# Slots of 240 rows, a first slot turned by one-hot products, and a first head in halves

## The edit

- A slot has 240 rows in two halves of 120 lanes, where it had 256 in halves of 128; the up-projection's moving tiles have 240 columns. There can be six further slots, where there could be five; they run by a branch, only if an expert has more than 240 rows.
- The first slot's rows are loaded when ten of the twelve tiles are scattered. The rows of the last two tiles are added in PSUM by products of their high and low parts with a tile of ones and zeros (row by place); only their row number and factor are loaded later. The up-projection takes the products by the low rows last in each group.
- The last x2 tile is projected in two halves of 256 columns; the transposes and the logits of the left half come ahead of the right half's. The TensorE work without a use (`keep_warm`) ahead of the first slot is gone.
- The routing steps on VectorE are fewer: logits are read in PSUM, some steps are merged.
- In the first head the queries are taken in halves, the loads are in another order, and ScalarE does one of the first three normalizations; clears and small copies go from GpSimd to VectorE and back.

```diff
-    ROWS = 2 * P128
+    HALF = 120
+    ROWS = 2 * HALF
     EXTRA = (N - 1) // ROWS
     PIECE = C * FE // 2
     ROW = DM + 2
-    REGION = N // ROWS + 1
+    REGION = (N - 2) // ROWS + 2
     BLOCKS = E // 2 * REGION
-    TILES = 2 * BLOCKS
-    FILLS = 8
+    TILES = BLOCKS * ROWS // P128
+    FILLS = 9
...
+            load_first(0, KEYS, 0)
+            load_first(0, KEYS, 1)
+            load_first(0, QUERIES, 0)
+            sp.wait_ge(first_in[KEYS], 32)
+            for w in (KEYS, QUERIES):
+                for half in range(2):
+                    load_first(1, w, half)
...
-            sp.wait_ge(scattered, 16 * NT)
-            sp.dma_start(rows_in[0][:], blocks_v[:, first_block(0)]).then_inc(rows_loaded[0], 16)
+            sp.wait_ge(scattered, 16 * (NT - LATE))
+            sp.dma_start(rows_in[0][0:HALF, :, 0:DM], blocks_v[:, first_block(0), :, 0:DM]).then_inc(early_rows_in, 16)
+            sp.wait_ge(late_scattered, 16 * LATE)
+            sp.dma_start(rows_in[0][0:HALF, :, DM:DM + 2], blocks_v[:, first_block(0), :, DM:DM + 2],
+                         allow_slow_non_contiguous=True).then_inc(rows_loaded[0], 16)
...
+                    own = 2 if isinstance(P, int) and P == g == 0 else 3
+                    for j in range(3 * g, 3 * g + own):
                         pr = probs[:, j]
                         nc.gpsimd.tensor_scalar(pr, pr, rden[:, j:j + 1], alone[:, j:j + 1],
-                                                ALU.mult, ALU.add).then_inc(norm_done, 1)
+                                                ALU.mult, ALU.add).then_inc(norm_done, 4 - own if j % 3 == 1 else 1)
...
+                if tt == NT - LATE:
+                    pool.wait_ge(early_rows_in, 16)
                 nc.gpsimd.indirect_dma_start(routed, bass.IndirectOffsetOnAxis(ap=dest[:, tt:tt + 1].bitcast(U32), axis=0),
-                                             x2[:, tt, :], None).then_inc(scattered, 16)
+                                             x2[:, tt, :], None).then_inc(scattered if tt < NT - LATE else late_scattered, 16)
...
-                    pe.wait_ge(first_low, 1 + w)
+                    pe.wait_ge(first_low, max(1, m))
                 else:
                     pe.wait_ge(second_low, 2 + 2 * w)
                     pe.wait_ge(bits_ready, m + 1)
+                    pe.wait_ge(proj_ready, 2)
...
+                    if isinstance(P, int) and P == 0 and j == 0:
+                        project_first(0, 3)
                     if isinstance(P, int) and P == 0 and j in (1, 2, 3, 4):
                         project_first(1, j - 1)
                         if j in (2, 3):
                             pe.wait_ge(bits_ready, 4)
-                            keep_warm(ps_t[1][:, 0:P128], 8)
+                            keep_warm(ps_t[1][:, 0:P128], 4)
...
+            def turn_left_of_last():
+                pe.wait_ge(x2_left, 1)
+                for c in range(C // 2):
+                    tr = nc.tensor.transpose(ps_s[1][:, 0, c * P128:(c + 1) * P128],
+                                             x2[:, NT - 1, c * P128:(c + 1) * P128], ident[:])
+                tr.then_inc(left_turned, 1)
+
+            def gate_logits(tt, chunks=range(C)):
+                wait(pe, z_made, tt)
+                if tt == NT - 1 and chunks[0] == 0:
+                    pe.wait_ge(x2T_left, 1)
+                else:
+                    wait(pe, x2T_made, tt + 1)
+                for c in chunks:
                     lg = nc.tensor.matmul(ps_p[:, 0:2 * E], x2T[tt % 2][:, c, :], gates[:, c, :],
                                           start=(c == 0), stop=(c == C - 1))
-                lg.then_inc(logits_made, 1)
-
-            def project(tt):
+                if chunks[-1] == C - 1:
+                    lg.then_inc(logits_made, 1)
...
+            def project(tt, part=0):
                 wait(pe, hs_low, tt + 1)
                 wait(pe, x2_made, tt - 1)
                 par = tt % 2
+                bank, cols = ps_t[par][:], slice(0, DM)
+                if tt == NT - 1:
+                    bank, cols = (ps_t[par], ps_o)[part][:, 0:DM // 2], slice(part * DM // 2, (part + 1) * DM // 2)
+                if part:
+                    pe.wait_ge(x2T_made, NT - 1)
                 for f in range(NF):
                     for n, (a_, b_) in enumerate(((hs_h, wo_h), (hs_h, wo_l), (hs_l, wo_h))):
-                        mm = nc.tensor.matmul(ps_t[par][:], a_[par][:, f, :], b_[:, f, :],
+                        mm = nc.tensor.matmul(bank, a_[par][:, f, :], b_[:, f, cols],
                                               start=(f == 0 and n == 0), stop=(f == NF - 1 and n == 2))
-                    if f == 1 and tt >= 2:
-                        ranks(tt - 2)
-                    if f == 3 and tt >= 1:
+                    if f == 3 and tt >= 1 and not part:
                         turn_x2(tt - 1)
-                    if f == 7 and tt >= 1:
+                    if f == 7 and tt >= 1 and not part:
                         gate_logits(tt - 1)
-                mm.then_inc(y_made, 1)
+                    if f == NF - 1 and 1 <= tt < NT - 1:
+                        ranks(tt - 1)
+                    if f == 5 and part:
+                        turn_left_of_last()
+                    if f == 6 and part:
+                        ranks(tt - 1)
+                mm.then_inc(y_left if tt == NT - 1 and not part else y_made, 1)
...
+            project(NT - 1, 1)
+
+            def place_in_first(c):
+                return first_row_banks[c // 2][:, (c % 2) * ROWS:(c % 2 + 1) * ROWS]
+
+            def turn_early(first, last):
+                pe.wait_ge(early_rows_in, 16)
+                pe.wait_ge(banks_cleared, 1)
+                for n in range(first, last):
+                    c, half = divmod(n, 2)
+                    nc.tensor.matmul(place_in_first(c)[:, half_cols(half)], rows_in[0][0:HALF, half, c * P128:(c + 1) * P128],
+                                     ident[0:HALF, 0:HALF], start=(half == 0 and c % 2 == 0), stop=False)
+
+            def add_late(i):
+                pe.wait_ge(onehot_made, i + 1)
+                pe.wait_ge(late_low, (1, 3)[i])
+                for c in range(C):
+                    for part in (late_h, late_l):
+                        mm = nc.tensor.matmul(place_in_first(c), part[i][:, c * P128:(c + 1) * P128], onehot[i][:],
+                                              start=False, stop=(i == LATE - 1 and c % 2 == 1 and part is late_l))
+                    if i == LATE - 1 and c % 2:
+                        mm.then_inc(rows_turned, 1)
+
+            gate_logits(NT - 1, range(0, C // 2))
             turn_x2(NT - 1)
-            idle_bank = ps_s[1][:, 1, 0:P128]
-            gate_logits(NT - 1)
-            keep_warm(idle_bank, 6)
+            turn_early(0, 2)
+            gate_logits(NT - 1, range(C // 2, C))
+            turn_early(2, 6)
             ranks(NT - 1)
-            keep_warm(idle_bank, 6)
+            turn_early(6, 8)
+            for i in range(LATE):
+                add_late(i)
...
+                high, low = (first_rowsT_h, first_rowsT_l) if s_ == 0 else (rowsT_h, rowsT_l)
+                pe.wait_ge(rowsT_high, 2 * s_ + 2 if s_ else 1)
                 for b in range(HB):
                     wait(pe, hidT_low, HB * (s_ - 1) + b + 1)
                     for i in range(CF // HB):
                         f = (CF // HB * b + i) * P128
-                        n = 0
                         for c in range(C):
-                            for a_, b_ in ((w1_h, rowsT_h), (w1_h, rowsT_l), (w1_l, rowsT_h)):
-                                mm = nc.tensor.matmul(hid_banks[b][:, i * ROWS:(i + 1) * ROWS],
-                                                      a_[:, side, c, f:f + P128], b_[:, c, :],
-                                                      start=(n == 0), stop=(n == 3 * C - 1))
-                                n += 1
+                            if s_ == 0 and f == 0 and c == C // 2:
+                                pe.wait_ge(rowsT_high, 2)
+                            for t, a_ in enumerate((w1_h, w1_l)):
+                                nc.tensor.matmul(hid_banks[b][:, i * ROWS:(i + 1) * ROWS], a_[:, side, c, f:f + P128],
+                                                 high[:, c, :], start=(c == 0 and t == 0), stop=False)
+                        if f == 0:
+                            pe.wait_ge(rowsT_low, 2 * s_ + 2)
+                        for c in range(C):
+                            mm = nc.tensor.matmul(hid_banks[b][:, i * ROWS:(i + 1) * ROWS], w1_h[:, side, c, f:f + P128],
+                                                  low[:, c, :], start=False, stop=(c == C - 1))
...
-                        mm = nc.tensor.matmul(out_banks[half][:], a_[:, c, half_cols(half)], b_[:, side, c, :],
+                        mm = nc.tensor.matmul(out_banks[half][0:HALF], a_[:, c, half_cols(half)], b_[:, side, c, :],
...
-            keep_warm(idle_bank, 36)
```

(109 more changed lines are left out.)

193 lines of the change are left out of this document (121 added, 72 removed).

## The computation

```python
# 1: q, k, v are (2, 8, 768, 64), proj is (64, 6)
q_bucket = sum(((q @ proj) > 0) * powers); k_bucket = sum(((k @ proj) > 0) * powers)
scores = where(q_bucket == k_bucket, scale * q @ k.T, -1e9)
attn = exp(scores - max(scores)); attn /= sum(attn) + 1e-9
x = attn @ v                                  # -> (1536, 512)
# 2: w_gate, w_val (512, 1536), w_out (1536, 512)
xn = x / rms(x) * rms_g
x = (silu(xn @ w_gate) * (xn @ w_val)) @ w_out
# 3: w_gate, w_output_gate (512, 8), w1 (8, 512, 1024), w2 (8, 1024, 512)
e_idx = argmax(x @ w_gate)
gate_w = softmax(x @ w_gate)[e_idx]; eom = sigmoid(x @ w_output_gate)
for e in range(8):
    rows = e_idx == e
    out[rows] = gate_w[rows] * eom[rows, e] * (relu(x[rows] @ w1[e]) @ w2[e])
```

## Baseline

| | before |
|---|---|
| median of runs, us | 776.9 |
| the profiled execution, us | 776.07 |
| its span, us | 774.3 |
| mean granted TensorE clock of it | 0.996 |
| PE busy, us | 754.2 (97%) |
| DVE, ACT, POOL busy, us | 476.7, 377.1, 313.0 |
| share of PE in the chain that ended last | 83% |
| matmuls of the up-projection (L1134): by the high rows, by the low rows | 512, 256 |

### Its profile

How to read it: one execution, slowest core, us unless ns; L and a number is a source line. 1 busy time by engine, 2 the same in 40 slices (tenths; PEclk the granted TensorE clock), 3 DMA queues, 4 the chain that set the end, 5 groups by cost and what they waited for, 6 DMA issues and landing times.

```text
span 774.3 us, 13374 instructions
## 1 busy us (share of the span) xinstructions
PE 754.2 (97%) x4562; PEld 688.4 (89%) x4562; DVE 476.7 (62%) x930; ACT 377.1 (49%) x671; POOL 313.0 (40%) x345
## 2 busy tenths in 40 slices
PE   7999999999999999999999999999979999999996
PEld 6789899888888999999999988888869998899995
DVE  6999999999987654334334344455554554565430
ACT  5888889888887311111111133534333444455431
POOL 7977877789788573333443001211210011000111
PEclk9999999999999999999999999999999999999999
DMA  7897679659501222111110040022352656765400
GB/s 205 216 271 212 191 202 231 191 137 239 133 10 44 78 76 63 41 41 41 41 52 29 0 164 25 21 84 76 137 184 87 229 193 223 254 217 197 157 25 23
DMA packets 54011, 97.53 MB, mean 126 GB/s; under 512 B 6761, under 2 KB 21109, under 8 KB 53960
## 3 DMA queue, kind: packets, MB, share of 16 engines
q1 hardware_dynamic: 49496, 86.48, 38.1%
q0 software_dynamic: 2240, 6.31, 2.1%
q10 hardware_dynamic: 2224, 4.08, 1.9%
HBM read 58.25 MB, written 22.10 MB: 104 GB/s over the span
## 4 chain that ended last, share of the span: by engine, by line
PE 83%; DVE 9%; issue 3%; ACT 2%; DMA 2%; POOL 1%; ACTq 0%; POOLq 0%; DVEq 0%
PE ps_t L1086 13%; PE ps_s L946 13%; PE ps_s L1134 12%; PE ps_t L946 6%; PE ps_t L899 6%; PE ps_t L1146 6%; PE ps_p L1146 6%; DVE pT_l L1460 4%; PE ps_o L946 3%; PE ps_p L946 3%; PE ps_s L885 3%; DVE negmax L1442 3%; PE ps_s L886 3%; PE ps_o L914 1%; PE ps_o L916 1%
## 5 line engine op out<-in xcount | busy, mean ns | idle before, releaser
L710 POOL TENSOR_SCALAR probs<-probs,rden,alone 128x768 f32<-128x768 f32 x96 | 93.9, 992 | 33.8 <-DVE rden L1454 33.7
L1460 DVE TENSOR_TENSOR pT_l<-ps_t,pT_h 128x384 fp32r<-128x384 f32 x192 | 97.6, 549 | 5.8 <-ACT pT_h L1209 4.7
L946 PE MATMUL ps_s<-xn,w_h 128*128 128x384 f32 x384 | 97.5, 334 | 0.0
L1199 ACT ACTIVATE probs<-ps_s,negmax 128x768 f32<-128x768 f32 x96 | 87.2, 908 | 17.5 <-DVE negmax L1442 16.9
L1209 ACT ACTIVATE pT_h<-ps_t 128x384 fp32r<-128x384 f32 x192 | 85.4, 492 | 16.6 <-PE ps_t L899 15.3
L1442 DVE TENSOR_REDUCE negmax<-ps_s 128x1 f32<-128x770 f32 x96 | 91.0, 948 | 4.0 <-PE ps_s L886 3.1
L1134 PE MATMUL ps_s<-rowsT_h,expert_w 128*128 128x256 f32 x512 | 92.4, 281 | 0.6 <-DVE rowsT_l L1745 0.6
L899 PE MATMUL ps_t<-ident,probs 128*128 128x128 f32 x576 | 87.4, 282 | 4.6 <-DVE pT_l L1460 2.7
L827 POOL DMA_INDIRECT out_dram<-rows_out,rows_in x16 | 15.8, 986 | 182.2 <-ACT rows_out L1360 182.2
L899 PEld LDWEIGHTS ps_t<-ident,probs 128*128 128x128 f32 x576 | 63.0, 140 | 24.4 <-DVE pT_l L1460 10.2
L1626 DVE TENSOR_TENSOR expert_w<-piece,expert_w 128x2048 fp32r<-128x2048 f32 x32 | 72.6, 2291 | 15.4 <-ACT expert_w L1338 15.1
(11 more groups left out here) (243 smaller groups left out, 1695.5 us busy)
## 6 DMA issues: line engine op xcount, KB each, us to landing
piece<-in_moe_w_dram SPq DMA_DIRECT2D x32, 1024.0 KB, 6.3
routed<-filler SPq DMA_DIRECT2D x56, 257.0 KB, 4.6
k_a<-qk_h SPq DMA_DIRECT2D x28, 192.0 KB
rows_in<-routed ACTq DMA_DIRECT2D x7, 514.0 KB, 3.7
rawv<-in_v_dram SPq DMA_DIRECT2D x8, 384.0 KB, 5.9
w_raw<-in_moe_w_gate_dram SPq DMA_DIRECT2D x12, 256.0 KB, 3.1
w_raw<-in_moe_w_val_dram SPq DMA_DIRECT2D x12, 256.0 KB, 3.4
wo_raw<-in_moe_w_out_dram SPq DMA_DIRECT2D x12, 256.0 KB, 2.6
```

The source lines that it names most:

```text
L710: nc.gpsimd.tensor_scalar(pr, pr, rden[:, j:j + 1], alone[:, j:j + 1], ALU.mult, ALU.add).then_inc(norm_done, 1)
L946: mm = nc.tensor.matmul(unit_banks[tg][w][:, 0:G], a_[par][:, w, c, :], xn_at(tg, part, c), start=(n == 0), stop=(n == 3 * C - 1))
L1199: nc.scalar.activation(probs[:, j].rearrange("p (a n) -> p a n", a=2), third(ps_s[j % 2]), ACT.Exp, bias=negmax[:, j:j + 1], accum_out=psu ...
L1460: nc.vector.tensor_tensor(pT_l[u % 4][:], ps_t[kt % 2][:, 0:G], pT_h[u % 4][:].bitcast(F32), ALU.subtract).then_inc(low_ready, 1)
```

## A guess before measuring

It took TensorE in the expert slots, and chains of short steps into the first slot and at the first head, as the bound: 9.5 - 0.5 + 5 + 1.5 = 15.5 us, 776.9 to about 761.5, range 756.5 to 767.

## Measured

Run time went down by 1.2%.

| | before | after |
|---|---|---|
| median of runs, us | 777.07 | 768.04 |
| range of four runs, us | 775.5 to 778.18 | 766.63 to 769.07 |
| the profiled execution, us | 776.07 | 769.07 |
| its span, us | 774.3 | 767.3 |
| mean granted TensorE clock of it | 0.996 | 0.992 |

The ratio is 0.9882 (95% interval 0.9862 to 0.9901): 9.0 us less, where 15.4 were forecast, and 768.04 lies above the range (756.5 to 767). No ninth slot ran: the up-projection's 448 and 64 matmuls by high rows are again eight slots. The profiled execution was the slowest of its four.

What follows compares the result with a forecast made beforehand.

Steps and rivals of the forecast that it cites:

- the way from the last x2 tile to the first slot: Into the expert slots: a shorter chain starts the first slot at about 572 us, 9.5 us less.
- work added there: On the way into the slots: the halved last tile and sixteen late products on TensorE give back about 0.5 us.
- the early rows should land at about 565: On the way into the slots: rows loaded before the last tile arrive at about 565 us.
- The slots: Up-projection: 240 columns save 7 ns a matmul, 0.7 us a slot, 5.5 over eight slots, counted as 5.
- The first head: At the kernel's start: 1.5 us less in all, as DVE gets more to clear.
- the two reasons I gave: First head: ScalarE takes one of three normalizations (1 us); scores need only half the queries' bits (about 1 us).
- a ninth slot: Behind the last slot: if one expert has over 240 rows, a ninth runs, ending at about 804 us; chance 7%.
- weights late for the third expert: In the slots: a smaller risk that slots which start earlier wait for the third expert's weights; no size given.

## Looking back

### Why the prediction was wrong

The direction was right and the size was not: 9.0 us of 15.4. The forecast was a sum: 9.5 us on the way from the last x2 tile to the first slot, less 0.5 for work added there, 5 in the slots and 1.5 at the first head. In the pair of profiles, the span fell by 7.0: the last x2 tile came 0.9 us later, the way from there to the first slot shrank by 3.1, the slots by 5.3, and the end after the last copy grew by 0.5. The new kernel's profiled execution was its slowest; in a second profile of it the span is 8.5 us less than before, and the same four terms are 0.1, 3.9, 5.3 and 0.5.

- **The step that failed: "the early rows should land at about 565".** They landed at 571.1 us. I took 2.84 us for the scatter and 3.73 for the load from places in the old trace where nothing was ahead of them. There the scatter ran alone, and the load had weight pieces only behind it, issued 0.4 and 2.0 us later. At their new place a weight piece of 1 MB was issued 1.3 us ahead of the scatter and another 2.4 us ahead of the load (DMA share 0.89), and scatter and load took 5.29 and 7.92 us. The way into the slots so took 12.8 us and not the forecast 6 to 7. This is the main cause, and it is shown: with nothing changed but the rows' load, with its wait for the tenth scatter, issued ahead of those two pieces, scatter and load took 2.7 and 4.7 us, the first slot started at 571.82, the way in took 6.1 us, and the kernel took 761.85 us. The forecast was 761.5 and 572. That the total comes so near is partly luck, as smaller errors cancel: the slots gave 0.3 us more than I counted, the last tile and the end of the kernel cost 0.9 us more.
- **The old trace had the right price.** In the kernel before, the same tenth scatter, issued among the same pieces, took 8.1 us from issue to landing; 2.84 was the smallest of its twelve, and the median was 4.0. (GpSimd's own instruction for it was longer too, 2.48 us against 0.96.) Its instruction, then its landing time:

```profile
558.92 2.48 POOL L821 DMA_INDIRECT routed<-x,dest  x1 [7.95 <-DVE x L1695]
```

```profile
routed<-x,dest POOLq DMA_INDIRECT x1, 8.1
```

- **Two consequences made the late rows dearer.** TensorE waited 3.8 us and then worked at a granted clock of 0.60 to 0.71; with transposes without a use in that wait the kernel took 764.9 us. And transposes of the early rows stand ahead of the last logits in TensorE's order, so the routing waited too; with the routing first it took 766.4. These gains don't add to the first, as all three repair one wait: with the rows in time, routing first made it worse, 764.7 against 761.85, since the transposes then no longer fill the routing's gaps. By two traces of that order, one at full clock, 1.3 us of this are the order itself and 1.6 the clock that fell in the gaps.
- **The slots: right.** 0.7 us a slot was said, from the times of matmuls of 256 and of 512 columns; 23.47 became 22.76. With 240 rows alone in the old kernel the slots took 5.8 us less, but the time fell by 3.8 only: loads and stores of 120 lanes are slower (0.9 and 0.5 us), and the profiled execution lost 1.3 us at its start.
- **The first head: the size was right, the mechanism only in part.** 1.5 us was forecast; the head's part alone gave 1.5 (0.7 to 2.3). In the pair of profiles nothing of it is seen; the new kernel's TensorE ran at half clock from 11 to 14 us of that execution; in the second profile of it, where the clock held, the projection of x2 started 0.7 us earlier than in the old kernel. But ScalarE's share of the normalization, one of the two reasons I gave, was not needed: with it back on GpSimd, the second head's queries copied early and the rows' load first, the time was 761.5, no worse than with the load's order alone.
- **Costs I did not count:** the rows' load in halves of 120 lanes (4.61 us for 3.73) and the last store (0.5 us). They are small; the 0.5 us I did count for the halved tile and the late products was 0.9 for the tile alone.
- **The risk that I named, a ninth slot, did not come.** The other, weights late for the third expert, didn't either: from the first slot on TensorE's chain has no wait for weights. I had looked for a clash of rows and weights behind the new start, and it lay in front of it.

What stays open: whether of the slower 120-lane transfers the lanes or the count of rows is the cause, and how the loss divides. The early rows landed 6.3 us later than with the load first; by these two traces 2.6 of them are the scatter, 3.2 the load and 0.6 the scatter's start, but no run changed one of them alone.

### What to carry to other kernels

When a transfer is moved to an earlier time, price it by what is in flight there, from a transfer of its kind at that place in the old trace, not by its duration in the old place, and issue it ahead of bulk loads that nobody wants yet. A filler on TensorE that looks useless, or useful work that stands between the steps of a chain, can hold the clock (764.9 us with a filler in the wait, 768.0 without; 761.85 with the transposes between the routing's steps, 764.7 with them behind): before taking it out or moving it behind the chain, read the granted clock of the stretch. Where work is to fill a wait, its inputs must be there first; otherwise, in an engine that works in order, it is the wait.

### What the runs showed of the hardware

An indirect scatter of 128 rows took 2.7 us from start to landing with no other transfer beside it, and 5.3 and 6.0 us when one 1 MB load of another queue was under way and a second began before it landed. With two such loads issued right behind it, it took 9.4 us, and there GpSimd's own instruction was 1.4 us longer. A load of 480 KB took 4.7 us when it was issued 0.4 us ahead of the first of two such loads, and 7.9 us when it was issued 2.4 us behind one.

Indirect stores of 120 rows land later than those of 128, from issue to landing (minimum, median, maximum of the sixteen output stores), before and then after:

```profile
DMA to landing us min/median/max: 2.4/2.7/2.7
```

```profile
DMA to landing us min/median/max: 2.9/3.2/3.3
```

The loads of a slot's rows, too, have a median of 4.7 us for 481.9 KB (120 lanes) where those of 514.0 KB (128 lanes) had 3.7. The Trainium skill ("DMA: Bandwidth & Descriptors", "Why a DMA increments its semaphore by 16 and not by 1") states that a copy runs on the largest number of engines, up to 16, that divides its outer sizes, which would be 15 for 120; no run here shows how many were used, and by that alone each engine would still carry the same eight lanes.

TensorE's granted clock fell behind a wait in some executions of one kernel and not in others (at 11 to 14 us in one profile of the new kernel, not in a second one of it). The two differ by 0.7 us at the start of the x2 projection (450.06 and 449.32 us); that the clock makes all of it isn't shown. Differences of that size between single profiles say nothing of an edit.
